# Seven-product pairs in the down-projection of a second MLP

### What does this kernel compute?

```python
def phi(x):
    proj = einsum('bhsd,df->bhsf', x, w_phi)
    proj = proj - max(abs(proj), axis=-1, keepdims=True)
    return concatenate([exp(proj), exp(-proj)], axis=-1)
q_p, k_p = phi(q), phi(k)
kv = einsum('bhsf,bhsd->bhfd', k_p, v)
z = sum(k_p, axis=2)
x = einsum('bhsf,bhfd->bhsd', q_p, kv) / (einsum('bhsf,bhf->bhs', q_p, z)[..., None] + 1e-6)
x = x.transpose(0, 2, 1, 3).reshape(B * S, H * D)
h = maximum(x @ w_in, 0)                  # first MLP
x = (h * h) @ w_out
gate = 1 / (1 + exp(-(x @ w_gate)))       # second MLP
out = (gate * (x @ w_val)) @ w_out2
```

### What does the change do?

In pairs 0 to 3 of blocks 4 and 5 (the last two blocks of the second MLP) the down-projection is made in seven products too. There the gates of the value unit, the sums of hidden tiles and the remainders of the seven operands are made on GpSimd, the tops on ScalarE; the sums lie in `x_diff`, so the differences for the next block's input come after the fourth pair. The products use two PSUM banks that the up-projection's value unit uses as well, with waits for them. Pairs 4 and 5 of these blocks have 48 matmuls of 384 columns, with the output features on the partitions, so that the output of two blocks is written features first and the host turns it. The weight sums of four pairs of the second MLP are made in the attention as well: units 1 to 4 make two sets (one of each MLP), units 5 and 6 one. The diff, cut to its core:

```diff
-    SEVENS = (0, 6, 4)
-    SUMMED = max(SEVENS)
+    SEVENS = (0, 6, 4, 0, 4, 4)
+    SUMMED = max(SEVENS[:NB])
+    SUMMED2 = SEVENS[-1]
+    SUMS = SUMMED + SUMMED2
...
+        def hidden(q):
+            return hid[:, units_of(q)[-1] % 3]
+
         def hidden_sums(q):
 
-            return hid[:, (q - 1) % 3]
+            return hid[:, (q - 1) % 3] if q < Q2 else x_diff[:, 0:2].rearrange("p i k c -> p (i k) c")
+
+        def sums_of(k):
+
+
+            t = (BATCHES - 1 - summed(k)[0]) * SEQ
+            return x[:, 0:2, t:t + DM], x[:, 2:4, t:t + DM]
...
         def seven(q):
 
-            return 0 <= q < Q2 and q % PAIRS[0] < SEVENS[q // PAIRS[0]]
+            if not 0 <= q < QS:
+                return False
+            blk, p, pairs = block_of(q)
+            return p < SEVENS[blk]
...
         def y_before(q):
 
-            return (2 * OPS - YN) * sevens(q) + (YN * q if q <= Q2 else YN * Q2 + ON * (q - Q2))
+            return sum(2 * OPS if seven(n) else results(n) for n in range(q))
+
+        def results(q):
+
+            return YN if q < Q2 or SEVENS[block_of(q)[0]] else ON
+
+        def turned(q):
+            return results(q) == YN
+
+        def sums_beside(u):
+
+
+            if not 1 <= u <= SUMMED:
+                return ()
+            return (2 * u - 2, 2 * u - 1) if u <= SUMMED2 else (SUMMED2 + u - 1,)
+
+        def summed(k):
+
+            return (k % 2, k // 2) if k < 2 * SUMMED2 else (0, k - SUMMED2)
+
+        def uses(k):
...
             def weight_sums_rest(k):
                 pool.wait_ge(t_hi, k + 1)
+                sums, tops = sums_of(k)
                 for i in range(2):
-                    r = nc.gpsimd.tensor_tensor(t_sums[:, i, :].bitcast(F32R), t_sums[:, i, :], t_tops[:, i, :],
+                    r = nc.gpsimd.tensor_tensor(sums[:, i, :].bitcast(F32R), sums[:, i, :], tops[:, i, :],
                                                 ALU.subtract)
                 r.then_inc(t_lo, 1)
 
             def unit(u, nxt, late):
                 nxt(True, 0)
                 nxt(True, 1)
-                if 1 <= u <= SUMMED:
-                    weight_sums(u - 1)
+                for k in sums_beside(u - 1)[1:]:
+                    weight_sums_rest(k)
+                for k in sums_beside(u)[:1]:
+                    weight_sums(k)
+                if u == 2 * (BATCHES - 2) + 1:
+                    pool.wait_ge(t_stored[1], 32 * SUMMED2)
                 late(0)
                 nxt(True, 2)
                 nxt(False, 0)
-                if 1 <= u <= SUMMED:
-                    weight_sums_rest(u - 1)
+                for k in sums_beside(u)[:1]:
+                    weight_sums_rest(k)
                 nxt(False, 1)
                 late(1)
                 nxt(False, 2)
+                for k in sums_beside(u)[1:]:
+                    weight_sums(k)
...
+            def gate(u, j):
+
+                q, at = pair_of(u), (slice(1, 3), slice(3, 4))[j]
+                pool.wait_ge(gated_set, 2 * (q - Q2) + j)
+                pool.wait_ge(sig_set, q - Q2 + 1)
+                pool.wait_ge(sum_set, 5 * u + 4 + j)
+                nc.gpsimd.tensor_tensor(hid[:, u % 3, at, :], hid[:, u % 3, at, :], hid[:, (u - 1) % 3, at, :],
+                                        ALU.mult).then_inc(gated_set, 1)
+
             def hidden_sum(q, i):
 
-                h, t = hid[:, q % 3], hidden_sums(q)
-                pool.wait_ge(sq_set, 2 * q + 2)
+                h, t = hidden(q), hidden_sums(q)
+                if q < Q2:
+                    pool.wait_ge(sq_set, 2 * q + 2)
+                else:
+                    pool.wait_ge(gated_set, 2 * (q - Q2) + 2)
+                    pool.wait_ge(a_used, q - Q2 + 1)
+                    pool.wait_ge(x_lo, OPS * (block_of(q)[0] + 1))
                 if i == 0 and seven(q - 1):
                     pool.wait_ge(op_lo, OPS * sevens(q))
                 elif i == 0:
...
             def put_together(blk):
 
-                pool.wait_ge(y_summed, y_before(PAIRS[0] * blk + SEVENS[blk]))
+                first = PAIRS[0] * blk if blk < NB else Q2 + PAIRS[1] * (blk - NB)
+                pool.wait_ge(y_summed, y_before(first + SEVENS[blk]))
                 for i, th in ((0, 1), (1, 1), (1, 0)):
-                    c = rows_of(blk, i, th)
+                    c = rows_of(blk % NB, i, th)
                     nc.gpsimd.tensor_tensor(c, c, u_sum[:], ALU.add).then_inc(c_set, 1)
...
                     pool.wait_ge(x_lo, OPS * blk)
+                    if blk > NB and SEVENS[blk - 1]:
+                        pool.wait_ge(op_lo, OPS * sevens(Q2 + PAIRS[1] * (blk - NB)))
...
+                    if seven(q) and n == units_of(q)[-1]:
+                        if q >= Q2:
+                            gate(n, 0)
+                            gate(n, 1)
                         for i in range(3):
                             hidden_sum(q, i)
                         for i in range(OPS):
...
+                    if blk >= NB and blk + 1 < 2 * NB and SEVENS[blk] == p > 0 and n == units_of(q)[-1]:
+                        for i in range(4):
+                            differ(blk + 1, i)
...
+                    if seven(n) and not seven(n + 1):
+                        put_together(blk)
                     if blk + 1 < 2 * NB:
...
+                mlp, pair = summed(k)
+                sp.dma_start(d_raw[:], (w_out, w_out2)[mlp][pair]).then_inc(dw_landed, 16)
...
                     sp.dma_start(dn_sums_of(q).rearrange("p a c n -> p (a c n)").bitcast(F32),
-                                 sum_kept[q % PAIRS[0]].rearrange("p a c n -> p (a c n)")).then_inc(dn_landed[q % 2], 16)
+                                 sum_kept[q % PAIRS[0] if q < Q2 else SUMMED + (q - Q2) % PAIRS[1]].rearrange("p a c n -> p (a c n)")).then_inc(dn_landed[q % 2], 16)
...
+                    mine = sums_beside(2 * b + s)
+                    for k in sums_beside(2 * b + s - 1)[1:]:
+                        keep_sums(k)
                     sp.wait_ge(k_lo, CUTS * (2 * b + s + 2))
                     load_k(2 * b + s + 2)
-                    if 1 <= 2 * b + s < SUMMED:
-                        keep_sums(2 * b + s - 1)
-                        load_for_sums(2 * b + s)
+                    if mine and mine[0] + 1 < SUMS:
+                        if len(mine) > 1:
+                            load_for_sums(mine[1])
+                        keep_sums(mine[0])
+                        if len(mine) == 1:
+                            load_for_sums(mine[0] + 1)
                     sp.wait_ge(q_lo, CUTS * (2 * b + s + 2))
                     load_q(2 * b + s + 2)
                     sp.wait_ge(kv_done, 2 * (2 * b + s) + 2)
                     load_v(2 * b + s + 2, s)
+                    if len(mine) > 1:
+                        load_for_sums(mine[1] + 1)
...
+                    if q >= Q2 and seven(q) and p < 2 and n == units_of(q)[0]:
+                        load_dn(q)
                 elif kind == "down":
                     if n + 2 < QS:
                         if prepared_dn(n + 2) is None:
-                            if not (n + 2 < Q2 and prepared_beside(n + 1) is not None):
+                            if n + 2 < Q2 and prepared_beside(n + 1) is None or \
+                                    n + 2 >= Q2 and not (seven(n + 2) and block_of(n + 2)[1] < 2):
                                 load_dn(n + 2)
...
-                        for i in range(ON):
+                        for i in range(results(n)):
                             r = result(n, i)
                             sp.wait_ge(y_summed, y_before(n) + i + 1)
-                            sp.dma_start(out_dram[blk - NB, r], out_tile(blk - NB, r)).then_inc(out_stored, 16)
-            sp.wait_ge(out_stored, 16 * NB * ON)
+                            if turned(n):
+                                sp.dma_start(out_turned[blk - NB, r // KC, r % KC],
+                                             sum_tile(blk - NB, r)).then_inc(out_stored, 16)
+                            else:
+                                sp.dma_start(out_dram[blk - NB, r], out_tile(blk - NB, r)).then_inc(out_stored, 16)
...
             def up(u, q):
                 blk, p, pairs = block_of(q)
                 n = prepared_up(u)
+                if u >= U2 and u % 2 == 1 and seven(q - 2):
+                    pe.wait_ge(y_summed, y_before(q - 1))
...
+                        if q >= Q2 and step == 3:
+                            pe.wait_ge(sum_set, 5 * units_of(q + 1)[-1] + 5)
+                        if q >= Q2 and step == 6:
+                            pe.wait_ge(a_used, q + 1 - Q2 + 1)
...
-                for n in range(YN if q < Q2 else ON):
+                for n in range(results(q)):
...
-                            if q < Q2:
+                            if turned(q):
                                 g = g_split[:, q % 2, gp, TILE_OF[c, r // KC], :]
```

(132 more changed lines are left out.)

### What did one profiled run look like?

How to read it: one execution, slowest core, us unless ns; L and a number is a source line. 1 busy time by engine, 2 the same in 40 slices (tenths; PEclk the granted TensorE clock), 3 DMA queues, 4 the chain that set the end, 5 groups by cost and what they waited for, 6 DMA issues and landing times.

```text
span 982.7 us, 15505 instructions
## 1 busy us (share of the span) xinstructions
PE 975.9 (99%) x5678; PEld 931.3 (95%) x5678; DVE 633.1 (64%) x1017; ACT 427.5 (44%) x723; POOL 651.9 (66%) x658
## 2 busy tenths in 40 slices
PE   8999999999999999999999999999999999999998
PEld 8999999899999999999999999999899999999997
DVE  6888888965445587765784555555565555555555
ACT  6777777885546354453444622332221113111110
POOL 4965555599998796995869998999912332421111
PEclk9999999999999999999999999999999999999999
DMA  7344443717769777557755447786975655765531
GB/s 198 103 145 137 141 140 117 248 65 251 269 226 360 308 273 295 213 194 285 283 204 196 180 161 263 291 307 222 365 283 215 220 209 193 238 255 193 193 118 65
DMA packets 50796, 211.85 MB, mean 216 GB/s; under 512 B 22688, under 2 KB 24736, under 8 KB 36384
## 3 DMA queue, kind: packets, MB, share of 16 engines
q1 hardware_dynamic: 50496, 210.62, 59.6%
q10 hardware_dynamic: 224, 0.23, 0.1%
HBM read 148.44 MB, written 62.39 MB: 215 GB/s over the span
## 4 chain that ended last, share of the span: by engine, by line
PE 97%; DVE 3%; issue 0%; DVEq 0%
PE ab_ps L927 20%; PE y_ps L977 15%; PE d_ps L927 12%; PE y_ps L973 12%; PE b_ps L927 7%; PE num_ps L844 6%; PE proj_ps L744 5%; PE y_ps L948 5%; PE kv_ps L765 5%; PE a_ps L927 5%; PE q_tr_ps L826 2%; PE b_ps L948 2%; PE a_ps L948 1%; PE kv_ps L759 1%; DVE row_max L1271 1%; DVE den L1287 1%
## 5 line engine op out<-in xcount | busy, mean ns | idle before, releaser
L440 POOL TENSOR_TENSOR g_split<-hid,g_split 128x384 fp32r<-128x384 f32 x128 | 126.3, 1023 | 202.1 <-ACT g_split L1196 195.4
L927 PE MATMUL ab_ps<-x_ops,up_w 128*128 128x384 f32 x1140 | 216.4, 335 | 0.4 <-DVE hid L1390 0.4
L927 PEld LDWEIGHTS ab_ps<-x_ops,up_w 128*128 128x128 f32 x1140 | 199.8, 188 | 1.9 <-DVE hid L1390 0.7
L1446 DVE TENSOR_TENSOR x<-y_ps,x 128x384 f32<-128x384 f32 (+1 forms) x194 | 119.7, 619 | 96.7 <-PE y_ps L973 50.2
L977 PE MATMUL y_ps<-dn_w,g_split 128*128 128x512 f32 x648 | 150.0, 390 | 0.0
L977 PEld LDWEIGHTS y_ps<-dn_w,g_split 128*128 128x128 f32 x648 | 121.4, 188 | 24.8
L927 PE MATMUL d_ps<-x_ops,up_w 128*128 128x384 f32 x720 | 144.1, 334 | 0.0
L927 PEld LDWEIGHTS d_ps<-x_ops,up_w 128*128 128x128 f32 x720 | 126.5, 188 | 0.0
L973 PE MATMUL y_ps<-g_split,dn_w 128*128 128x384 f32 x672 | 118.2, 334 | 0.0
L973 PEld LDWEIGHTS y_ps<-g_split,dn_w 128*128 128x128 f32 x672 | 116.6, 188 | 0.0
L1402 DVE TENSOR_TENSOR hid<-ab_ps,hid 128x384 f32<-128x384 f32 x114 | 63.5, 557 | 80.6 <-PE ab_ps L927 80.3
(11 more groups left out here) (105 smaller groups left out, 1677.6 us busy)
## 6 DMA issues: line engine op xcount, KB each, us to landing
up_w<-up_kept SPq DMA_DIRECT2D x40, 1792.0 KB, 7.7
up_kept<-up_w SPq DMA_DIRECT2D x20, 1792.0 KB, 8.8
dn_w<-dn_kept SPq DMA_DIRECT2D x28, 1024.0 KB, 4.8
dn_kept<-dn_w SPq DMA_DIRECT2D x14, 1024.0 KB, 6.6
d_raw<-w_out SPq DMA_DIRECT2D x20, 512.0 KB, 5.1
dn_w<-sum_kept SPq DMA_DIRECT2D x10, 1024.0 KB, 7.0
sum_kept<-x SPq DMA_DIRECT2D x12, 512.0 KB, 3.7
q_in<-q_t SPq DMA_DIRECT2D x8, 576.0 KB, 4.0
```

Of the source, the lines that this page charges most:

```text
L440: nc.gpsimd.tensor_tensor(g_split[:, q % 2, 1, at, :], hid[:, u % 3, at, :], g_split[:, q % 2, 0, at, :].bitcast(F32), ALU.subtract).then_ ...
L927: mm = nc.tensor.matmul(bank[side(u)], up_w[u % 3][:, wp, a, k * P:(k + 1) * P], x_ops[:, i, xp, k, :], start=i < 3 and k == 0 and m == 0, ...
L1446: nc.vector.tensor_tensor(to, of, to, ALU.add).then_inc(y_summed, 1)
```

### How long did it take before?

| | us |
|---|---|
| median of 3 runs | 984.09 (983.89 to 984.33) |
| profiled execution, its own time | 984.51 |
| its span on the core | 982.7 |
| TensorE busy | 975.9 (99%) |
| TensorE weight loads busy | 931.3 (95%) |
| VectorE busy | 633.1 (64%) |
| ScalarE busy | 427.5 (44%) |
| GpSimd busy | 651.9 (66%) |

### What did the forecast say?

The prediction took TensorE to bound the kernel before and after the change. Its sum was 984.1 - 6.9 (net saving) + 0.5 (stalls) = 977.7 us; it predicted 977.6 us, between 976.3 and 981.5, with chance 0.86 of faster.

### Faster or slower?

The kernel now needs 2.4% more time.

The changed kernel takes 1009.18 us, the median of 7 runs (1004.17 to 1009.72), against 984.09 us (983.74 to 985.4): a ratio of 1.0244, interval 1.023 to 1.0257. It is slower by 25 us; 977.6 us was forecast. The profiled execution took 1004.17 us by its own time, with a span of 1002.4 us.

A forecast was written before the change was run, and what follows sets the result against it.

The forecast's parts named there:

- the added casts in the attention: Attention: four more casts of 1.47 us on VectorE, busy 26.14 of 30 us, about fit its idle gaps.
- The term: Attention: stalls from the four added VectorE casts, taken as 0.5 us in all.
- the saving: Last two blocks of the second MLP: 7.4 us saved by eight pairs, 0.5 us given back, net 6.9 us off.
- A seven-product pair: Second MLP: seven products take 7.27 us against 8.20 us for 36 matmuls, 0.93 us saved in each of eight pairs.
- two plain pairs with the features on the partitions: Same blocks: 48 matmuls of 384 columns, two pairs in 16.64 us; four such pairs give 0.5 us back.
- The rival that the prediction named: Second MLP: seven products wait over 1.1 us each for shared banks or GpSimd's operands in eight pairs, 986 us; chance slower 0.07.

### Why was the prediction wrong?

**The main cause.** The change makes VectorE wait in its program order, in four attention units, for weight sums that GpSimd begins too late. The cast of a unit's second set stands near the start of the next unit's work on VectorE; GpSimd makes that set at the end of its own unit, behind a division for which it idles 5.6 to 6.1 us. VectorE stands still for 3.5 us, the scores and reciprocals queued behind the cast don't need it but wait with it, and TensorE waits 3.2 us four times. With the same instructions in another order, the sums ahead of that division and their loads issued in time for it, the kernel took 979.8 us in place of 1009.2. That is the whole loss and some 5 us more, since that kernel is quicker than the one before the change (984.8 us beside it); the cause is shown.

**The step that failed.** The prediction priced the added casts in the attention by their length, 1.47 us each, set them against VectorE's idle gaps, and took 0.5 us for stalls; the sums that GpSimd makes for them had no place in it. That the work itself is nearly free was right: ordered well, all of it costs nothing that can be measured (979.8 us with it, 980.0 us with the second set left out of the attention). What was left out is the moment at which the operand is ready. A cast that fits into the idle time still blocks its engine when it stands in the queue before its operand; the code showed both places, the sums at the end of GpSimd's unit and the cast third in VectorE's next one. The term came to some 29 us (1009.2 against 979.8) and not 0.5. Without it the kernel lies inside the range that was forecast (976.3 to 981.5 us), but not by the forecast's sum: the saving was 4.2 us and not 6.9, and a start of the MLPs that came 0.8 us earlier than before the change (203.7 against 204.5 us), which nobody forecast, made up for some of it.

**The second term that nobody had: the clock.** About half of those 29 us isn't waiting. In the profiled execution the granted clock of TensorE fell, after the second, third and fourth of these waits, to the lower of its two levels (1.2 GHz in place of 2.4) for some 7 us of work (16 records of one matmul group took 3.04 us in place of 1.90; 0.89 in the mean over 30 us), and came back while TensorE was working; each time cost 3.3 us. With 13 matmuls whose result nobody reads put into each wait, so that VectorE waits as before but TensorE does not stand still, the clock stayed at 1.00 and the kernel took 994.4 us: by the medians about 15 us are the clock's, 14.6 us the waiting's. The Trainium skill, in "TensorE: Matmul & The Clock Gate", section "What's actually happening", says that the throttled state is the default and that activity releases it; the run with the filled waits agrees so far that work inside the waits kept the clock up, while no run here shows which state is the default. The first wait of the profiled execution, 3.23 us, left the clock alone, while the second, of 3.21 us, did not: equal waits need not cost the same. That execution is also the quickest of the seven (1004.2 us), at a mean clock of 0.99 where the others had 0.984 to 0.986. It lost 9.8 us by the clock; where the others lost the remaining 5 us no profile shows.

**What was right, and what of it was too large.** A seven-product pair does take 0.95 us less than a plain one of 36 matmuls (21.84 against 22.79 us from one down-projection to the next; 0.93 was forecast), and two plain pairs with the features on the partitions take 16.64 us. But of the 6.9 us forecast only 4.2 came in the two blocks (269.1 us from the start of the fifth block of the two MLPs to the last matmul, 273.3 before). Each block gives back 0.87 us (a product of 1.04 us took 1.91 with the wait ahead of it) when VectorE, which makes the last of the four sums of hidden tiles, again in order waits 1.27 us for a sum that GpSimd makes after its gates, so that the next up-projection starts its seventh product late, and 0.49 us in the last seven-product pair (7.77 us in place of 7.28), where the additions that empty a bank of the down-projection's own stand behind a gate on VectorE: 2 x 1.36 = 2.7 us. The rival that the prediction named, a wait of over 1.1 us per pair for the banks shared with the up-projection or for GpSimd's operands, did not come: six of the eight down-projections in seven products run through, and the two that wait do so for the other bank. Of the 4.2 us the profiled execution kept 3.3: the end behind the last matmul is some 0.3 us shorter than before the change, but the MLP blocks ahead of these two took 1.2 us longer (502.9 against 501.7 us). In those blocks TensorE waited 0.8 us behind a gate that took VectorE 3.38 us while GpSimd was busy; the rest was not followed up.

This is the first of these losses, in the first of the two blocks: VectorE of the changed kernel in order of time; L1520 is the last sum of hidden tiles:

```profile
749.98 1.36 DVE L1520 TENSOR_TENSOR x_diff<-hid,x_diff 128x384 f32<-128x384 f32 x1 [1.27 <-POOL x_diff L519]
751.26 0.54 DVE L1515 TENSOR_TENSOR hid<-ab_ps,hid 128x384 f32<-128x384 f32 x1
```

The Trainium skill, in "SBUF — State Buffer", section "SBUF: two separate sides", says that a VectorE operation with two SBUF inputs and a GpSimd operation that reads SBUF exclude each other on a shared port pair, the later one blocking. The trace agrees so far: L1520, with both inputs in SBUF and GpSimd busy beside it, took 1.25 to 1.36 us in all eight pairs, additions of the same size with one input in PSUM took 0.56, and a gate of that size, with both inputs in SBUF too, also took 0.56 while GpSimd stood idle for 12.75 us. The gate (VectorE) and the end of that idle time (GpSimd):

```profile
827.13 0.56 DVE L1568 TENSOR_TENSOR hid<-hid 128x384 f32<-128x384 f32 x1
```

```profile
830.77 3.94 POOL L491 TENSOR_TENSOR g_split<-hid,g_split 128x384 fp32r<-128x384 f32 x4 [12.75 <-PE y_ps L1050]
```

A gate multiplies and L1520 subtracts, and no run here took GpSimd away from L1520 itself.

### What carries over to other kernels?

When work is added to an engine with free time, check for each instruction when its operand is ready against where it stands in that engine's queue; a sum of busy times says nothing about it. Put the producer into a gap that it already idles in, ahead of its own next wait, and start its loads in time for that. And price a wait of TensorE with what comes after it: here four waits of 3.2 us cost about as much again in clock.

### What did the runs show of the hardware that was not expected?

The clock's share: four waits of 3.2 us on TensorE were followed by a lower clock that cost about 15 us by the medians (9.8 us in the execution that was profiled), and work without use inside the waits brought it back. A float32 matmul of 128 columns took 0.22 us and leaves two records in the trace, whereas three transposes of 128 columns took 0.33 us with one record each, which is why 27 filling matmuls lasted twice as long as estimated. And a VectorE subtraction of 128x384 with both inputs in SBUF took 1.25 to 1.36 us beside a busy GpSimd, against 0.56 for an addition with one input in PSUM and 0.56 for a product with both in SBUF beside an idle GpSimd.
